# A gated linear recurrence ahead of two expert layers: the first chunks' work in a new order on every engine

**Profile.** How to read it: one execution, slowest core, us unless ns; L and a number is a source line. 1 busy time by engine, 2 the same in 40 slices (tenths; PEclk the granted TensorE clock), 3 DMA queues, 4 the chain that set the end, 5 groups by cost and what they waited for, 6 DMA issues and landing times.

```text
span 1394.9 us, 34317 instructions
## 1 busy us (share of the span) xinstructions
PE 1316.1 (94%) x12765; PEld 1201.2 (86%) x12766; DVE 1004.2 (72%) x1880; ACT 347.9 (25%) x849; POOL 403.5 (29%) x550
## 2 busy tenths in 40 slices
PE   7878888789999999989999999999999999999996
PEld 7767777778998999978999999999999999999996
DVE  5777777556666666678777777777777777777775
ACT  3556565420201111132111111111111111111110
POOL 1022222133444442564131312122121313131325
PEclk8999999989999999999999999999999999999999
DMA  6666654445333330100000000000000000000003
GB/s 143 155 132 133 142 115 103 124 128 181 114 108 114 114 109 25 35 23 13 12 23 11 13 21 12 23 11 23 12 23 11 23 11 23 11 23 11 11 17 118
DMA packets 101967, 85.55 MB, mean 61 GB/s; under 512 B 57520, under 2 KB 93488, under 8 KB 101872
## 3 DMA queue, kind: packets, MB, share of 16 engines
q1 hardware_dynamic: 78336, 44.62, 13.1%
q10 hardware_dynamic: 20464, 29.89, 7.0%
q0 software_dynamic: 3072, 9.71, 1.9%
HBM read 68.01 MB, written 16.18 MB: 60 GB/s over the span
## 4 chain that ended last, share of the span: by engine, by line
PE 85%; DVE 6%; issue 4%; DMA 2%; POOL 1%; ACT 1%; SPq 0%; ACTq 0%; POOLq 0%; DVEq 0%
PE bank L1313 23%; PE bank L1315 23%; PE bank L1314 23%; PE bank L861 9%; PE bank L1349 2%; POOL out_dram L855 1%; PE bank L1019 1%; PE bank L1025 1%; PE bank L1320 1%; PE bank L1210 1%; DMA gram_blocks<-R 1%; DVE sums L2226 1%; DVE Y L1893 1%; DVE terms L1854 1%; DVE X L1896 1%
## 5 line engine op out<-in xcount | busy, mean ns | idle before, releaser
L2241 DVE SCALAR_TENSOR_TENSOR y_all<-bank,aux_all,y_all 128x384 f32<-128x384 f32 x360 | 218.0, 616 | 102.4 <-PE bank L1315 100.1
L2226 DVE TENSOR_TENSOR sums<-bank,sums 128x512 f32<-128x512 f32 x336 | 223.7, 688 | 58.9 <-PE bank L1315 45.8
L1757 ACT ACTIVATE gTh<-sums 128x512 fp32r<-128x512 f32 x192 | 110.9, 624 | 614.4 <-PE bank L1315 610.6
L1313 PE MATMUL bank<-v2h,gTh 128*128 128x384 f32 x768 | 257.3, 335 | 1.4 <-DVE y_all L2241 0.7
L1315 PE MATMUL bank<-v2h,gTl 128*128 128x384 f32 x768 | 257.2, 335 | 0.0
L1314 PE MATMUL bank<-v2l,gTh 128*128 128x384 f32 x768 | 256.9, 335 | 0.0
L699 POOL TENSOR_TENSOR w_split_sb<-w_raw,w_split_sb 128x384 fp32r<-128x384 f32 (+1 forms) x98 | 110.3, 1173 | 156.9 <-ACT w_split_sb L1711 142.6
L1313 PEld LDWEIGHTS bank<-v2h,gTh 128*128 128x128 f32 x768 | 144.2, 188 | 3.9 <-DVE y_all L2241 1.0
L1314 PEld LDWEIGHTS bank<-v2l,gTh 128*128 128x128 f32 x768 | 144.1, 188 | 1.8
L1315 PEld LDWEIGHTS bank<-v2h,gTl 128*128 128x128 f32 x768 | 144.1, 188 | 0.0
L2230 DVE SCALAR_TENSOR_TENSOR gTl<-sums,gTh 128x512 fp32r<-128x512 f32 x192 | 139.6, 768 | 4.6 <-ACT gTh L1757 1.5
(11 more groups left out here) (248 smaller groups left out, 2633.4 us busy)
## 6 DMA issues: line engine op xcount, KB each, us to landing
w_raw<-in_moe_w_dram ACTq DMA_DIRECT2D x13, 1536.0 KB, 6.8
xs_in<-x_rows SPq DMA_DIRECT2D x31, 203.0 KB, 2.4
v_raw<-in_moe_w_dram SPq DMA_DIRECT2D x15, 384.0 KB, 3.1
kq_sb<-in_kq_dram SPq DMA_DIRECT2D x28, 192.0 KB, 4.2
vt_sb<-in_vt_dram ACTq DMA_DIRECT2D x20, 192.0 KB, 2.7
vA_raw<-in_moe_w_dram SPq DMA_DIRECT2D x15, 256.0 KB, 2.6
kq_sb<-in_kq_dram SPq DMA_DIRECT2D x14, 256.0 KB, 5.4
x_rows<-zeros SPq DMA_DIRECT2D x15, 203.0 KB, 3.6
```

What stands on the lines that cost most here:

```text
L1313: pe.matmul(dst, lh, rh, start=first, stop=False)
L1757: act.activation(sum_place(gTh, k), sums[:, SUM_TILE[k]], ACT.Relu).then_inc(g_hi, 1)
L2226: dve.tensor_tensor(out_, x, y, ALU.add).then_inc(sum_ok, 1)
L2241: dve.scalar_tensor_tensor(out=a, in0=src, scalar=share, in1=a, op0=ALU.mult, op1=ALU.add).then_inc(acc_ok, 1)
```

**Timings so far.**

| | before |
|---|---|
| time, median of 3 runs | 1394.8 us (1392.82 to 1396.74) |
| the profiled execution, time / span | 1396.75 us / 1394.9 us |
| PE busy / DVE busy / ACT busy / POOL busy, share of the span | 94% / 72% / 25% / 29% |
| chain that ended last: PE / DVE / issue / DMA | 85% / 6% / 4% / 2% |
| granted TensorE clock, mean | 0.981 of full speed |

**Task.**

```python
def _attn_ref(q, k, v, beta):                      # B, H, S, D = 4, 8, 768, 48
    k_n = k / (np.linalg.norm(k, axis=-1, keepdims=True) + 1e-06)
    state = np.zeros((B, H, D, D), dtype=np.float32)
    for t in range(S):
        kt, vt, bt = (k_n[:, :, t], v[:, :, t], beta[:, :, t, None])
        y[:, :, t] = np.einsum('bhd,bhde->bhe', q[:, :, t], state)
        v_old = np.einsum('bhde,bhd->bhe', state, kt)
        state = state + bt[:, :, :, None] * np.einsum('bhd,bhe->bhde', kt, vt - v_old)
    return y

x = _moe_ref(x=x, **moe_kwargs)       # 3072 tokens x 384, top 1 of 8 experts, 384 -> 1024 -> 384, relu
return _moe2_ref(x=x, **moe2_kwargs)  # 4 experts of the same shape, every token, weighted by domain_probs
```

**Patch.** The prologue's instructions are put in a new order on all engines. The Gram products of chunks 0 to 3 alternate between banks 0, 3 and banks 4, 5 (before: bank 0 alone for chunks 1 and 2), so that all four chunks' products are taken ahead of the first inverse, the last two of them with `squares` and `gram_scaled` earlier on ACT. The key lengths of chunks 2 and 3 are taken on GpSimd with only the two reciprocals on DVE, as chunks 4 and up were. The loads of chunk 2's keys and key rows are issued earlier, `blocks_in(1)` is shared by two queues, and the inverse of chunk 2 stands ahead of the products of queries in DVE's stream.

```diff
+IN_SP = 5
...
 def gram_bank(n, p):
-    return bank[3] if n == 0 and p == 1 else bank[0] if n < 3 else bank[p]
+    first = ((0, 3), (4, 5), (0, 3), (4, 5))
+    return bank[first[n][p]] if n < 4 else bank[p]
...
 def query_bank(n, p):
-    return bank[1] if n < 3 else bank[p]
+    return bank[6] if n < 2 and p == 1 else bank[1] if n < 2 else bank[p]
...
         sp.wait_ge(y_clear, n + 1)
-        for u in range(NU // 2 if n == 0 else 0, NU):
+        for u in range(NU // 2 if n == 0 else 0, IN_SP if n == 1 else NU):
             rows, cols = slice(BS * u, BS * u + BS), slice(BS * (u % 4), BS * (u % 4) + BS)
...
     sp.dma_start(const_sb[:], const).then_inc(const_in, 16)
-    blocks_written(0, NU // 2, NU)
-    blocks_out(0)
     load_kt(2, 0)
     load_kt(2, 1)
+    blocks_written(0, NU // 2, NU)
+    load_k(2, 0)
+    load_k(2, 1)
     load_q(1, 0)
     load_q(1, 1)
-    load_k(2, 0)
-    load_k(2, 1)
-    blocks_written(1, NU // 2, NU)
-    blocks_out(1)
-    inverse_written(0)
-    blocks_in(0)
+    blocks_out(0)
     load_kt(3, 0)
...
     load_vt(0, 1)
+    blocks_written(1, NU // 2, NU)
     load_k(3, 0)
     load_k(3, 1)
+    blocks_out(1)
     load_q(2, 0)
     load_q(2, 1)
+    blocks_in(0)
+    blocks_written(2, NU // 2, NU)
+    load_kt(4, 0)
+    load_kt(4, 1)
     sp.dma_start(wg[:], gates).then_inc(wg_in, 16)
+    blocks_out(2)
+    load_vt(1, 0)
+    load_vt(1, 1)
+    inverse_written(1)
+    blocks_written(3, 0, NU // 2)
+    blocks_in(1)
+    blocks_written(3, NU // 2, NU)
     load_q(3, 0)
     load_q(3, 1)
+    blocks_out(3)
     sp.dma_start(p_sb[:], probs).then_inc(p_in, 16)
...
     load_k(4, 1)
-    inverse_written(1)
-    load_kt(4, 0)
-    load_kt(4, 1)
-    blocks_in(1)
-    blocks_written(2, NU // 2, NU)
-    blocks_out(2)
-    load_vt(1, 0)
-    load_vt(1, 1)
-    blocks_written(3, 0, NU)
-    blocks_out(3)
-    sp.wait_ge(read_mm, 2)
     inverse_written(2)
...
         ss, rt, a, b = (norms[:, i, :] for i in range(4))
-        pool.wait_ge(floor_inverse, n - 3)
+        pool.wait_ge(floor_inverse, n - 1)
         pool.tensor_tensor(a, ss, b, ALU.mult).then_inc(length_link, 1)
-        pool.wait_ge(length_link, 2 * (n - 4) + 1)
+        pool.wait_ge(length_link, 2 * (n - 2) + 1)
         pool.tensor_tensor(b, rt, a, ALU.add).then_inc(length_link, 1)
-        pool.wait_ge(length_link, 2 * (n - 4) + 2)
+        pool.wait_ge(length_link, 2 * (n - 2) + 2)
         pool.tensor_scalar(length[:, n, :], b, 0.5, 1e-6, ALU.mult, ALU.add).then_inc(length_ok, 1)
...
         a, r = norms[:, 2, :], norms[:, 4, :]
-        pool.wait_ge(length_inverse, n - 3)
+        pool.wait_ge(length_inverse, n - 1)
         pool.tensor_tensor(a, beta_sb[:, n, :], r, ALU.mult).then_inc(gain_link, 1)
-        pool.wait_ge(gain_link, 2 * (n - 4) + 1)
+        pool.wait_ge(gain_link, 2 * (n - 2) + 1)
         pool.tensor_tensor(gain[:, n, :], a, r, ALU.mult).then_inc(gain_link, 1)
-        pool.wait_ge(gain_link, 2 * (n - 4) + 2)
+        pool.wait_ge(gain_link, 2 * (n - 2) + 2)
         pool.tensor_scalar(minus_gain[:, n, :], gain[:, n, :], -1.0, None, ALU.mult).then_inc(gain_ok, 1)
...
     pool.wait_ge(cleared, 3)
+    roots_floored(2)
+    lengths_refined(2)
+    gains_taken(2)
     pool.wait_ge(vt_in[0], 32)
...
     pool.tensor_tensor(vt_sb[:, 0], vt_sb[:, 0], length[:, 0].unsqueeze(2).to_broadcast([128, NPAIR, D]), ALU.mult).then_inc(vt_ok, 2)
+    roots_floored(3)
+    lengths_refined(3)
+    gains_taken(3)
     for c in range(NC):
...
         pe.wait_ge(k_in[n % NKQ], loads_of(n))
-        if n >= 3:
+        if n >= 4:
             pe.wait_ge(r_ok, 2 * n)
             pe.wait_ge(pt_ok, 2 * n - 1 + p)
-        elif n:
-            pe.wait_ge(r_ok, 2 * n + p)
+        elif n >= 2:
+            pe.wait_ge(r_ok, 2 * n - 2)
...
         pe.wait_ge(q_in[n % NKQ], loads_of(n))
-        if n >= 3:
+        if n >= 4:
             pe.wait_ge(r_ok, 2 * n + p + 1)
-        elif n or p:
-            pe.wait_ge(pt_ok, 2 * n + p)
+        elif n == 3:
+            pe.wait_ge(pt_ok, 5 + p)
+        elif n == 2:
+            pe.wait_ge(r_ok, 5)
+            pe.wait_ge(pt_ok, 3)
+        elif n:
+            pe.wait_ge(pt_ok, p + 1)
...
             pe.wait_ge(vt_ok, 2)
-            pe.wait_ge(r_ok, 2)
+            pe.wait_ge(r_ok, 6 + p)
         else:
...
         pe.wait_ge(delta_ok, 2 * c + p + 1)
+        if c == 0:
+            pe.wait_ge(r_ok, 8)
+            pe.wait_ge(pt_ok, 4)
         if c >= 1:
...
     query_product(0, 1)
-    keep_warm(28)
+    gram_product(2, 0)
+    gram_product(2, 1)
+    query_product(1, 0)
+    keep_warm(8)
+    gram_product(3, 0)
+    gram_product(3, 1)
+    query_product(1, 1)
     pe.wait_ge(inverse_out, 16)
-    keep_warm(20)
+    keep_warm(14)
     level16_left(0)
-    query_product(1, 0)
+    query_product(2, 0)
     level16_right(0)
-    gram_product(2, 0)
-    query_product(1, 1)
+    query_product(2, 1)
     level32_left(0)
-    gram_product(2, 1)
-    level32_right(0)
-    query_product(2, 0)
-    query_product(2, 1)
     pe.wait_ge(const_in, 16)
     pe.wait_ge(wg_in, 16)
-    gram0(0)
+    level32_right(0)
     solve0(0)
     solve1(0)
-    gram1(0)
     advance0(0)
...
     left16(0)
-    query0(0)
     delta0(0)
...
     delta1(0)
+    query0(0)
     left32(0)
...
         act.wait_ge(r_mm, 2 * n + p + 1)
+        if n == 3:
+            act.wait_ge(r16_ok, 1)
+            act.wait_ge(r32_ok, 1)
         for i in range(NH):
...
-    def first_in():
-        act.wait_ge(inverse_out, 16)
-        act.wait_ge(y_clear, 1)
-        for u in range(NU // 2):
+    def blocks_in(n, first, last):
+        act.wait_ge(inverse_out, 16 * (n + 1))
+        act.wait_ge(y_clear, n + 1)
+        for u in range(first, last):
             rows, cols = slice(BS * u, BS * u + BS), slice(BS * (u % 4), BS * (u % 4) + BS)
-            act.dma_start(Y[rows, 0, :, cols], inverse_blocks[0, u].rearrange("h j i -> j h i")).then_inc(y0_in[0], 16)
+            act.dma_start(Y[rows, n, :, cols], inverse_blocks[n, u].rearrange("h j i -> j h i")).then_inc(y0_in[n], 16)
...
     root(1)
+    squares(2)
     gram_scaled(1, 0)
+    root(2)
     gram_scaled(1, 1)
     blocks_written(1)
+    squares(3)
+    gram_scaled(2, 0)
+    act.wait_ge(const_in, 16)
+    level32_rows(0)
     act.wait_ge(substituted, 1)
     act.dma_start(inverse_blocks[0].rearrange("u h j i -> (u h) (j i)"), inverse[:, 0, 0:BS * BS]).then_inc(inverse_out, 16)
-    squares(2)
-    root(2)
-    act.wait_ge(const_in, 16)
+    gram_scaled(2, 1)
+    root(3)
+    blocks_in(0, 0, NU // 2)
+    blocks_written(2)
     level16_rows(0)
-    first_in()
-    level32_rows(0)
+    gram_scaled(3, 0)
     left16_taken(0)
-    squares(3)
-    gram_scaled(2, 0)
+    gram_scaled(3, 1)
+    level16_rows(1)
+    squares(4)
     left32_taken(0)
-    root(3)
-    gram_scaled(2, 1)
-    blocks_written(2)
-    level16_rows(1)
+    blocks_in(1, IN_SP, NU)
     level32_rows(1)
...
     def first_expert_up():
...
-    gram_scaled(3, 0)
-    gram_scaled(3, 1)
+    values(1, 0)
     load_kt(5, 0)
-    squares(4)
+    values(1, 1)
     load_kt(5, 1)
...
     root(4)
-    values(1, 0)
+    load_vt(2, 0)
     x_taken(0, 0)
-    load_vt(2, 0)
-    values(1, 1)
     load_vt(2, 1)
     x_taken(0, 1)
+    level16_rows(2)
     left32_taken(1)
-    level16_rows(2)
     level32_rows(2)
...
         dve.wait_ge(sq_ok, n + 1)
-        if n >= 5:
+        if n >= 3:
             dve.wait_ge(length_ok, n)
...
     def floors_inverted(n):
-        dve.wait_ge(floor_ok, n - 3)
+        dve.wait_ge(floor_ok, n - 1)
         dve.reciprocal(norms[:, 3, :], norms[:, 2, :]).then_inc(floor_inverse, 1)
...
     key_lengths(1)
+    squares_summed(2)
     dve.wait_ge(const_in, 16)
...
     dve.wait_ge(eye_ok, 1)
-    for i in range(1, HB):
+    for i in range(1, 4):
         substitute(0, i)
+    floors_inverted(2)
+    for i in range(4, 7):
+        substitute(0, i)
+    lengths_inverted(2)
+    substitute(0, 7)
     join_left(0)
     join_right(0)
-    squares_summed(2)
     query_masked(0, 1)
-    key_lengths(2)
-    for i in range(1, HB):
+    squares_summed(3)
+    for i in range(1, 4):
         substitute(1, i)
+    floors_inverted(3)
+    for i in range(4, 7):
+        substitute(1, i)
+    lengths_inverted(3)
+    substitute(1, 7)
+    join_left(1)
     blocks_turned(0)
-    join_left(1)
+    join_right(1)
     query_masked(1, 0)
     level16_taken(0)
-    join_right(1)
     query_masked(1, 1)
-    squares_summed(3)
+    for i in range(1, 6):
+        substitute(2, i)
     level32_taken(0)
-    query_masked(2, 0)
-    key_lengths(3)
-    query_masked(2, 1)
+    substitute(2, 6)
+    substitute(2, 7)
     delta_taken(0, 0)
...
     blocks_turned(1)
+    join_left(2)
     state_taken(0, 0)
     state_taken(0, 1)
+    join_right(2)
     squares_summed(4)
-    for i in range(1, 6):
-        substitute(2, i)
+    query_masked(2, 0)
+    level16_taken(1)
+    query_masked(2, 1)
```

(8 more changed lines are left out.)

**Outcome.** Faster: a run takes 0.75% less time than it did.

| | before | changed |
|---|---|---|
| median of 4 runs each | 1395.12 us | 1385.11 us (1382.3 to 1385.3) |
| ratio, 95% interval | | 0.9925 (0.9905 to 0.9945) |
| the profiled execution, time / span | 1396.75 / 1394.9 us | 1382.3 / 1380.5 us |
| repeated on a second chip, medians and ratio | 1393.92 us | 1382.46 us, 0.9914 (0.9883 to 0.9946) |
| repeated on a third chip, medians and ratio | 1392.85 us | 1383.01 us, 0.9917 (0.9895 to 0.9938) |

The change gains 10 to 11.5 us. Single executions of one kernel lie up to 6 us to either side of its median (1387.92 to 1400.21 us around 1393.92 in the kernel before), so a single profile places a step in the kernel, but its span is no measure of the gain.

What follows compares the result with a forecast made beforehand. TensorE in the expert layers sets the end; before the loop, DRAM trips and serial VectorE inversions limit. Earlier start and removed wait, 7 to 8 us, less 2 us, gave near 6 us: 1389 us, range 1383 to 1396.

Steps and rivals of the forecast that it cites:

- this inversion: Chunk 2's inversion on VectorE before the loop: estimated to start around 45 us and end around 58 us.
- An earlier start of the loop: Recurrence loop's start: 3 to 4 us earlier, through chunk 3's key lengths leaving VectorE and no Gram product before the first solve.
- The 4.18 us wait for chunk 2's inverse: Early in the loop: the inverse returns from DRAM at about 70 us, ahead of its use, so the 4.18 us wait goes.
- The forecast's two terms: Earlier loop start of 3 to 4 us and the removed 4.18 us wait, together 7 to 8 us.
- A charge of 2 us for the crowded start: Prologue's start: early loads delay chunk 0's blocks through DRAM and the first inverse leaves more ACT work; 2 us lost.
- The shift is carried to the end: From loop to kernel end: the gain near 6 us is kept, since nothing later waits on a fixed time.

**Why the prediction was right, and which terms were off.**

**The main cause.** The forecast was 1389 us, faster with a chance of 0.58; measured were 1385.11 us against 1395.12 us, a ratio of 0.9925 (0.9905 to 0.9945), and 0.9914 and 0.9917 on two more chips. The cause is that chunk 2's blocks reach VectorE early and that it inverts them ahead of chunk 1's last steps, in time in which it had been idle or had work that now stands elsewhere, and no longer between those steps. The forecast put this inversion at about 45 to 58 us, and it ran from 45.31 to 58.0 us instead of 59.46 to 68.4. With chunk 2's inversion put back to its old place on VectorE and the reading of its blocks held until the first state was taken, so that the inversion began at 60.75 us instead of 45.3 to 46.9 us, and with all else as changed but chunk 3's blocks, held with them, the kernel took 1394.14 us: equal to the kernel before (ratio 1.0005, 0.9986 to 1.0024), where the changed kernel took 1382.46 us on the same chip. With the old place alone and the blocks left early, the inversion beginning at 54.5 us, it took 1388.52 us against 1383.01 us. So the old place costs about half of the gain and the late arrival on top of it the other half; but the parts overlap, since in both runs chunk 2's masked products of keys and queries, which had stood ahead of the inversion before the change, still follow it, which is some 3 us of the loop's start, and a third edit (key lengths, below) delays the same start. The early Gram products are what makes the blocks early (chunk 2's scaled product was ready at 32.8 us instead of 49.2); neither they nor the banks were undone by themselves.

**An earlier start of the loop, put at 3 to 4 us.** Right in kind and too small: this is the term that was mis-sized most. The loop began at 66.2, 66.4 and 67.0 us in three profiles of the changed kernel and at 71.6 and 76.0 us in two of the kernel before, 7.3 us apart on the means. Against the one profile that the forecast was read from it was 4.6 to 5.4 us. In both profiles before the loop began 12.2 us after chunk 2's blocks reached VectorE (59.46 and 63.82 us), and in the second they came later because chunk 1's inverse took 6.77 instead of 4.43 us to DRAM and the reading of chunk 2's blocks 4.32 instead of 2.19 us: the start hung on transfers that vary, and one profile did not show it.

The clock was not in the forecast at all. With chunk 2 late, TensorE waits, and the granted clock falls to 0.5, its lower level of 1.2 GHz, for work that follows. The mean over 55 to 95 us was 0.91 and 0.82 before, 0.79 with the blocks held back, and 0.96, 0.96 and 1.00 in the changed kernel. The Trainium skill, in "TensorE: Matmul & The Clock Gate", section "HAM oscillation — how this bites in real kernels", describes a kernel whose waits for DMA between bursts of matmuls put it back to the lower clock again and again. The trace agrees as far as the order of events: with the blocks held back TensorE was all but idle from 60 to 64 us, and the clock was 0.50 to 0.58 from 62 to 76 us. What the clock cost in time no run separates.

**The 4.18 us wait for chunk 2's inverse goes.** It went (0, 0.78 and 0 us in three profiles), but it was worth nothing on top of the earlier start, and this is where the forecast's sum was wrong in kind. VectorE waited 5.64 us for TensorE a few instructions later, and with the inverse's return held back so that a wait of 4.67 us stood there again, level 32 of chunk 2 still came at 86.97 us (85.33 to 87.61 in the changed kernel). On the means the loop's start and level 32 of chunk 2 are both 7.3 us earlier than before (86.3 against 93.6 us for the latter), so nothing was gained between them. The forecast's two terms came to 7 to 8 us together, and what was measured at chunk 2 is 7.3 us: that the sum fits is luck, a start put too small and a wait that counted for nothing.

**A charge of 2 us for the crowded start.** The delay was real and the charge too large. Chunk 0's blocks took 8.99 us through DRAM instead of 6.48, with the DMA share of the first 28 us at 0.89 instead of 0.71, and VectorE began to invert them at 22.75 us instead of 20.79. But from level 16 of chunk 0 to its level 32 the first profiles have 4.8 us instead of 8.1: before, TensorE had chunk 2's Gram products between the two and stood still there for 2.58 us, and level 32 of chunk 0 was taken at 48.1, 49.2 and 49.7 us against 48.1 and 48.2 before. That is 0.9 us on average, not 2. Up to chunk 2 the forecast's sum was 6 us net and the measured one 7.3; another 3.4 us are there by chunk 11 (10.6 us on the means), in the pace of the loop or in the profiles' spread, where the forecast had nothing.

**The shift is carried to the end.** For the change as a whole it is: 7.3 us at chunk 2 and 10.6 us at chunk 11 on the means, 10 to 11.5 us in the whole time. For smaller shifts it is shown by the times alone. With 5.4 us of extra matmuls on TensorE ahead of the loop and all else as changed the loop began about 4 us later and the kernel took 1387.27 us, ratio 0.9973: 2 to 5 us lost by the medians and 7 to 8 by the ratio, while its one profile has no delay left at chunk 2 (87.04 us). With the key lengths of chunks 2 and 3 put back on VectorE the loop began at 69.64 us, about 3 us later, and the kernel took 1385.16 us, ratio 0.9963: 0 to 3 us lost by the medians, 5 to 7 by the ratio, as much by the ratio as with chunk 2's inversion at its old place (0.9962 and 0.9959, with the loop's start at 69.5 and 69.7 us). Across these runs the ratio rises with the loop's start: 0.9914 to 0.9925 at 66 to 67 us, 0.9959 to 0.9973 at 69.5 to 70.4 us, 1.0005 at 76.0 us. Only the run with the inverse's return held back stands aside, with 0.9948 (0.9927 to 0.9969) at 66.8 us.

**What stays open.** From chunk 2 to chunk 11 the profiles of the kernel before took 181.1 and 180.1 us. The nine executions with the changed prologue, whole or with one thing undone, took 172.4 to 178.1 us for the same loop. That leaves 2 us or more that no run attributes; the spread of 6 us within the nine shows how much of it can be chance. That chunk 2's inversion at its old place costs 5.5 us in time, while two profiles of that kernel have level 32 of chunk 2 at 86.63 and 88.47 us against 85.33 to 87.61, is open too. With the early blocks alone, and everything else as before, no run was made; there VectorE had waited for the blocks for 0.71 and 2.39 us only.

**What to carry to other kernels.**

In a software pipeline that is filled by hand, ask which later stage's input can be had during the idle stretches of the first one, and free what stands in its way (here PSUM banks and the order of the queues): the reordering that brought chunk 2's inversion forward by 14 us or more was worth about 10 us, and loads that crowded the very first microseconds cost 1 us at the first inverse. Read the place where the next stage starts from more than one profile: here it differed by 4.3 us between two profiles of the same kernel. Do not add a removed wait to an earlier start unless the next engine in the pass is free to use both. Where TensorE is the engine that is left waiting, look at the granted clock behind the wait as well as at the wait.

**What was not expected of the hardware.**

- The clock was down long after a wait. With chunk 2's blocks held back TensorE was busy 0.16 and 0.21 us in the two windows of 2 us from 60 to 64 us, and the granted clock of the windows from 62 to 76 us was 0.50 to 0.58, although TensorE worked through three of them (2.00 of 2 us); between, from 66 to 70 us, it stood mostly still again (1.16 and 0.00 us). In the changed kernel the windows from 60 to 76 us are all at 1.00.
- TensorE stopped for 2.19 us inside a group of matmuls that has no wait in it (73.60 to 75.79 us, one matmul before the group's end), and the granted clock was 0.60 in the 2 us from 76 us on. The other two profiles of the changed kernel have it at the same matmul, with 2.47 and 1.65 us. The kernel before has pauses inside such groups in its second pass (1.46 and 2.40 us). The profile names no releaser, and no run took it apart.
